# Attention, token mixer and experts on one core: local values as channel by token, a mask matmul, and pooled values divided after their matmul

## What was changed

The mask is put into PSUM by a matmul of an identity with the mask, and the local scores accumulate onto it. The local values are formed as channel by token: the window of v is loaded as weights (64 columns) and the turned local weights are streamed, where before the turned weights (32 columns) were loaded and v streamed. The five transposes of `spread`, and the copies x_nat and up on ACT, are gone. The pooled weights are no longer scaled on DVE; four matmuls with a constant matrix give four times their sum, plus a small term, on every output partition, and DVE takes its reciprocal and multiplies the pooled values by it. The sums of q over four tokens move from DVE to two additions on POOL. The small term of the local sum is a 39th column. Loops over the two heads are moved inside. The diff is cut to its core.

```diff
-UPC = LAST
+UPC, SUMC = 2 * P, 2 * P + LAST
+LCOL = 2 * SD
+NCH = 2 * ST
...
                 mixing = mix_steps(n // NP_ - 1)
-        if n < 2:
-            steps.append(("pool_qk", n + 1))
+        if n + 1 < UNITS:
+            steps.append(("pool_q", n + 1))
...
         if n < UNITS:
             steps.append(("pooled_exps", n))
-        if 2 <= n < UNITS - 1:
-            steps.append(("pool_qk", n + 1))
+        if n + 1 < UNITS:
+            steps.append(("pool_k", n + 1))
...
-        if n >= 2:
-            steps.append(("spread", n - 2))
-        if n < UNITS:
-            steps.append(("norm_pooled", n))
...
             def scores(n):
                 i, j, sc = n % NR, n % 2, score_banks(n)
-                pe.wait_ge(qk_summed, n + 1)
+                pe.wait_ge(q_sum, n + 1)
+                pe.wait_ge(k_sum, n + 1)
+                if n == 0:
+                    pe.wait_ge(consts_done, 1)
                 bank_free(("scores", n))
-                for h in range(2):
-                    half = slice(64 * h, 64 * h + D)
-                    for a in range(2):
+                for a in range(2):
+                    for h in range(2):
+                        half = slice(64 * h, 64 * h + D)
                         done = mm(psum[0:QD, sc[h], a * SD:(a + 1) * SD],
                                   qd[half, j, a * QD:(a + 1) * QD], kd[half, j, :], True, True)
                 done.then_inc(pool_scored, 1)
+                for h in range(2):
+                    mm(psum[:, sc[h], LCOL:LCOL + ST * WIN], identR[:, :], lmaskR[:, :], True, False)
                 for t in range(ST):
-                    for h in range(2):
-                        half = slice(64 * h, 64 * h + D)
-                        for r in range(rows(t) // GRP):
+                    for r in range(rows(t) // GRP):
+                        for h in range(2):
+                            half = slice(64 * h, 64 * h + D)
                             g, part = 4 * t + r, GRP * r + (64 * h if t == ST - 1 else 0)
-                            c0 = 2 * SD + t * WIN
+                            c0 = LCOL + t * WIN
                             done = mm(psum[part:part + GRP, sc[h], c0:c0 + WIN],
                                       q_in[half, i, g * GRP:(g + 1) * GRP],
-                                      k_in[half, i, g * GRP:g * GRP + WIN], True, True)
+                                      k_in[half, i, g * GRP:g * GRP + WIN], False, True)
                 done.then_inc(local_scored, 1)
...
             def turns(n):
                 j, t2 = n % 2, bank["T2", n]
-                pe.wait_ge(pp_norm, n + 1)
+                pe.wait_ge(*drained["scores", n])
...
-                pe.transpose(psum[0:D, T1, 0:P], p_loc[:, j, 8, :], ident[:, :])
-                for c in range(4):
-                    done = pe.transpose(psum[:, T0, c * P:(c + 1) * P],
-                                        p_loc[:, j, 2 * c:2 * c + 2, :].rearrange("p a b -> p (a b)"),
-                                        ident[:, :])
+                for h in range(2):
+                    last = slice(64 * h, 64 * h + 64)
+                    pe.matmul(psum[0:D, T1, last], p_loc[:, j, ST * h + ST - 1, :], ident[:, last],
+                              start=True, stop=True, skip_group_check=True)
+                for h in range(2):
+                    for c in range(2):
+                        at = ST * h + 2 * c
+                        done = pe.transpose(psum[:, T0, (2 * h + c) * P:(2 * h + c + 1) * P],
+                                            p_loc[:, j, at:at + 2, :].rearrange("p a b -> p (a b)"),
+                                            ident[:, :])
                 done.then_inc(local_turned, 1)
 
             def values(n):
                 j, i = n % 2, n % 2
-                pe.wait_ge(*drained["T0", n])
+                for t in ("T0", "T1", "T2"):
+                    pe.wait_ge(*drained[t, n])
                 pe.wait_ge(s_win[i], 16 * ST * (n // 2 + 1))
+                pe.wait_ge(v_sum, n + 1)
                 bank_free(("values", n))
                 for t in range(ST):
                     part, last_t = 64 * (t % 2), t == ST - 1
+                    for r in range(rows(t) // GRP):
+                        for h in range(2):
+                            c, col = (2 * h + t // 2, GRP * r) if not last_t else (4, 64 * h + GRP * r)
+                            o = t // 2 * P + GRP * r
+                            mm(psum[64 * h:64 * h + D, O0 + t % 2, o:o + GRP],
+                               v_win[part:part + WIN, i, 4 * (t // 2) + r, 64 * h:64 * h + D],
+                               pT_loc[part:part + WIN, j, c, col:col + GRP], True, True)
+                for kt in range(2):
                     for h in range(2):
-                        for r in range(rows(t) // GRP):
-                            c, col = (4 * h + t, GRP * r) if not last_t else (8, 64 * h + GRP * r)
-                            o = t // 2 * P + 64 * h
-                            done = mm(psum[GRP * r:GRP * (r + 1), O0 + t % 2, o:o + D],
-                                      pT_loc[part:part + WIN, j, c // 2, col:col + GRP],
-                                      v_win[part:part + WIN, i, 4 * (t // 2) + r, 64 * h:64 * h + D],
-                                      True, True)
+                        side = slice(64 * h, 64 * h + D)
+                        mm(psum[side, O1, UPC:UPC + SD], vd[:, n % NR, kt, side],
+                           pT_pool[0:QD, j, h, kt, :], kt == 0, kt == 1)
+                for kt in range(2):
+                    for h in range(2):
+                        side = slice(64 * h, 64 * h + D)
+
+                        k = slice(0, QD + 1 - kt)
+                        done = mm(psum[side, O0, SUMC:SUMC + SD], fours[k, :], pT_pool[k, j, h, kt, :],
+                                  kt == 0, kt == 1)
                 done.then_inc(valued, 1)
...
-            def spread(n):
-                j, i = n % 2, n % NR
-                pe.wait_ge(nat_done, n + 1)
-                pe.wait_ge(v_sum, n + 1)
-                for s in range(ST):
-                    m, t = rows(s), O0 if s < 4 else O1
-                    pe.transpose(psum[:, t, s % 4 * P:s % 4 * P + m], x_nat[0:m, s, :],
-                                 ident[0:m, 0:m])
-                for h in range(2):
-                    for kt in range(2):
-                        done = mm(psum[64 * h:64 * h + D, O1, UPC:UPC + SD],
-                                  vd[:, i, kt, 64 * h:64 * h + D], pT_pool[:, j, h, kt, :],
-                                  kt == 0, kt == 1)
-                done.then_inc(spread_done, 1)
...
-                sl = s_loc[:, n % 2, :, :]
+                sl = s_loc[:, n % 2, :, 0:WIN]
...
-                                              bias=nm[:, j, c:c + 1], scale=SC_POOL,
-                                              accum_out=sum_pool[:, j, c:c + 1])
+                                              bias=nm[:, j, c:c + 1], scale=SC_POOL)
...
-                    act.wait_ge(spread_done, n - 1)
-                copy(pT_pool[:, j, 1, :, :],
+                    act.wait_ge(valued, n - 1)
+                copy(pT_pool[0:QD, j, 1, :, :],
...
-            def values(n):
-                act.wait_ge(valued, n + 1)
-                if n:
-                    act.wait_ge(spread_done, n)
-                for o, tiles in ((0, slice(0, 4, 2)), (1, slice(1, 5, 2))):
-                    copy(x_nat[:, tiles, :],
-                         psum[:, O0 + o, 0:2 * P].rearrange("p (a d) -> p a d", a=2))
-                copy(x_nat[0:LAST, 4, :], psum[0:LAST, O0, 2 * P:3 * P]).then_inc(nat_done, 1)
-
-            def spread(n):
-                act.wait_ge(spread_done, n + 1)
-                if n > 1:
-                    act.wait_ge(*drained["values", n - 2])
-                copy(up[:, n % 2, :], psum[:, O1, UPC:UPC + SD], 1.0 / FACTOR).then_inc(up_done, 1)
...
-            def pool_qk(n):
+            def pool_k(n):
                 i, j = n % NR, n % 2
                 dve.wait_ge(s_qk[i], 32 * (n // NR + 1))
                 if n > 1:
                     dve.wait_ge(pool_scored, n - 1)
-                dve.tensor_reduce(qd[:, j, :], q_in[:, i, :].rearrange("p (a f) -> p a f", f=FACTOR),
-                                  AX.X, ALU.add)
                 dve.tensor_reduce(kd[:, j, :], k_in[:, i, REACH:REACH + S].rearrange(
-                    "p (a f) -> p a f", f=FACTOR), AX.X, ALU.add).then_inc(qk_summed, 1)
+                    "p (a f) -> p a f", f=FACTOR), AX.X, ALU.add).then_inc(k_sum, 1)
...
             def consts():
+                dve.memset(pT_pool[64:QD + 1, :, :, :, :], EPS)
                 dve.wait_ge(s_const, 32)
                 dve.tensor_copy(ident16[:, :], ident[:, :])
                 dve.tensor_copy(causal16[:, :], causal[:, :])
+                dve.tensor_copy(identR[:, :], ident[:, :])
+                dve.wait_ge(s_lmask, 16)
```

(140 more changed lines are left out.)

10 lines of the change are left out of this document (6 added, 4 removed).

## The program it belongs to

```python
# batch 4, 8 heads, 576 tokens, head_dim 64, factor 4; scale = 1 / sqrt(64)
def sm_attn(qq, kk, vv):
    s = scale * np.matmul(qq, kk.transpose(0, 1, 3, 2))
    s = s - np.max(s, axis=-1, keepdims=True)
    a = np.exp(s)
    a = a / (np.sum(a, axis=-1, keepdims=True) + 1e-09)
    return np.matmul(a, vv)
q_d = q.reshape(B, H, Sd, factor, D).mean(axis=3)      # the same for k_d, v_d
out_up = np.repeat(sm_attn(q_d, k_d, v_d), factor, axis=2)
mask = np.abs(pos[:, None] - pos[None, :]) < factor
scores = np.where(mask, scale * np.matmul(q, k.transpose(0, 1, 3, 2)), -1000000000.0)
scores = scores - np.max(scores, axis=-1, keepdims=True)
attn = np.exp(scores)
attn = attn / (np.sum(attn, axis=-1, keepdims=True) + 1e-09)
x = out_up + np.matmul(attn, v)                        # heads joined: 4 x 576 x 512
u = x + token mixing of x; then channel mixing, then the experts
```

## The kernel as it stood

| what | value |
|---|---|
| median of three runs | 805.13 us (804.0 to 808.89) |
| the profiled execution's own time | 809.06 us |
| its span in the trace | 806.8 us |
| mean granted TensorE clock | 0.968 |
| busy: PE, DVE, ACT, POOL | 762.3, 373.4, 271.7, 123.8 us |
| first stage | from 0 to about 200 us of the span |

### Profiler output for the unedited kernel

How to read it: one execution, slowest core, us unless ns; L and a number is a source line. 1 busy time by engine, 2 the same in 40 slices (tenths; PEclk the granted TensorE clock), 3 DMA queues, 4 the chain that set the end, 5 groups by cost and what they waited for, 6 DMA issues and landing times.

```text
span 806.8 us, 17479 instructions
## 1 busy us (share of the span) xinstructions
PE 762.3 (94%) x7392; PEld 684.8 (85%) x7392; DVE 373.4 (46%) x866; ACT 271.7 (34%) x808; POOL 123.8 (15%) x140
## 2 busy tenths in 40 slices
PE   3798988979999999999999999999999999999997
PEld 2676867868999999999999999988788788788776
DVE  5787685864452312131213112625645645644542
ACT  1654453444340302020112111124444444444441
POOL 3553232320020000000000000450200300200000
PEclk9999987979999999999999999999799999999997
DMA  7664342420300000000000000300000100100011
GB/s 228 170 200 138 98 149 77 124 65 2 132 26 2 1 2 1 2 1 1 1 1 2 1 1 1 105 1 2 1 1 2 53 7 1 41 20 1 15 46 59
DMA packets 34924, 35.81 MB, mean 44 GB/s; under 512 B 2656, under 2 KB 24352, under 8 KB 34848
## 3 DMA queue, kind: packets, MB, share of 16 engines
q1 hardware_dynamic: 34848, 34.72, 14.2%
HBM read 29.99 MB, written 4.72 MB: 43 GB/s over the span
## 4 chain that ended last, share of the span: by engine, by line
PE 79%; DVE 9%; issue 3%; ACT 3%; POOL 2%; DMA 2%; SPq 1%; DVEq 0%; ACTq 0%; POOLq 0%
PE psum L595 71%; PE psum L800 3%; PE psum L673 2%; PE psum L688 1%; PE psum L637 1%; DVE s_loc L1103 1%; PE psum L832 1%; DVE wc2l L1068 1%; POOL wpl L1330 1%; PE psum L645 1%; DVE nmx L1266 1%; DVE m_loc L1101 1%; DVE s_loc L1096 1%; DMA wt1l_raw<-w_tok 1%; SPq L522 1%
## 5 line engine op out<-in xcount | busy, mean ns | idle before, releaser
L965 ACT ACTIVATE hh<-psum 128x288 fp32r<-128x288 f32 x96 | 39.5, 411 | 244.9 <-PE psum L595 244.9
L595 PE MATMUL psum<-hh,wc2h 128*128 128x288 f32 x384 | 114.0, 297 | 1.0 <-DVE wc2l L1068 1.0
L595 PE MATMUL psum<-uh,wc1h 128*128 128x288 f32 x384 | 113.5, 296 | 0.0
L595 PE MATMUL psum<-hl,wc2h 128*128 128x288 f32 x384 | 113.3, 295 | 0.0
L595 PE MATMUL psum<-uh,wc1l 128*128 128x288 f32 x384 | 113.1, 294 | 0.0
L595 PE MATMUL psum<-ul,wc1h 128*128 128x288 f32 x384 | 113.0, 294 | 0.0
L595 PE MATMUL psum<-hh,wc2l 128*128 128x288 f32 x384 | 112.9, 294 | 0.0
L1156 DVE SCALAR_TENSOR_TENSOR hl<-psum,hh 128x288 fp32r<-128x288 f32 x96 | 43.9, 457 | 109.2 <-ACT hh L965 109.2
L1011 ACT ACTIVATE p_e<-psum,nmx 128x128 f32<-128x128 f32 (+4 forms) x80 | 45.6, 570 | 92.0 <-DVE nmx L1266 92.0
L595 PEld LDWEIGHTS psum<-hh,wc2h 128*128 128x128 f32 x384 | 71.9, 187 | 1.9 <-issue 1.7
L595 PEld LDWEIGHTS psum<-hh,wc2l 128*128 128x128 f32 x384 | 72.3, 188 | 0.0
(11 more groups left out here) (158 smaller groups left out, 1734.2 us busy)
## 6 DMA issues: line engine op xcount, KB each, us to landing
v_win<-v SPq DMA_DIRECT2D x64, 80.0 KB
k_in<-kT SPq DMA_DIRECT2D x16, 291.0 KB, 4.2
q_in<-qT SPq DMA_DIRECT2D x16, 288.0 KB, 3.1
v_rows<-v SPq DMA_DIRECT2D x32, 144.0 KB
out<-outs SPq DMA_DIRECT2D x16, 256.0 KB, 2.0
wc1l_raw<-w_ch SPq DMA_DIRECT2D x12, 256.0 KB, 3.3
wc2l_raw<-w_ch SPq DMA_DIRECT2D x12, 256.0 KB, 4.9
wpl_raw<-w_proj SPq DMA_DIRECT2D x4, 386.0 KB, 4.6
```

The lines of the kernel that those rows point to most:

```text
L595: return pe.matmul(o, lhsT, rhs, start=first, stop=last, skip_group_check=True)
L965: act.activation(hh[:, m, :], psum[:, bank["ch1", b, z, m], 0:HALF], ACT.Relu).then_inc(hh_done, 1)
```

## A guess before measuring

No single engine was taken to set the first stage's pace; about 1 us gained in each of six early and six or so DVE-paced mixed units made 12 us, giving 793 us, between 778 and 808.

## Measured

Slower: a run takes 0.57% more time than it did.

| kernel | median | ratio to before | 95% interval |
|---|---|---|---|
| before (20 runs beside it) | 804.9 us | | |
| after (20 runs) | 809.56 us | 1.0057 | 1.0035 to 1.0078 |

The forecast was 793 us, between 778 and 808. The change made the kernel slightly slower, by 4.7 us of medians. The profiled execution of the changed kernel took 809.3 us, with a span of 807.4 us. That of the kernel before took 809.06 us, 4 us more than its median, so the two traces differ by only 0.2 us in all: they show where time moved, and the medians show the result. Ratios here come from fast runs alone with their intervals and are not quotients of two medians, from which they differ by up to 0.2%.

A forecast was written before the change was run, and what follows sets the result against it.

The forecast's parts named there:

- net DVE gives back about 1 us per unit: Attention units: DVE loses scaling (0.85 us), sums of q (0.73) and more, gains a long reciprocal; about 1 us net less.
- six early units and six mixed ones: First stage: six units before token mixing and six or so DVE-paced units with it each gain about 1 us.
- The estimate of the reciprocal itself: DVE in each unit: a reciprocal of 144 elements, at 8 ns an element from two short ones, takes 1.3 us.
- about level, 0 to 0.5 us more per unit: PE in each attention unit: transposes go, sum and mask matmuls come; its work grows by 0 to 0.5 us.
- the four terms: PE per unit: sums like pooled values (0.72 us), mask at most 0.5, wider loads unsized, five transposes gone (0.80).
- The one left without a size: PE's local values: 72 loads, filling 0.89 us, go from 32 to 64 columns and may stretch; no amount given.
- The way to the other side: Wider loads double (0.9 us in 16 units), sums add PE work, reciprocal holds DVE: near 815 us; over 1% slower, 0.12.

## Afterwards

### Why the prediction was wrong

It forecast 793 us, 12 us faster; 809.6 us was measured, 4.7 us slower.

**The main cause is the new division of the pooled values.** It forms the sums with four matmuls, and DVE takes a reciprocal of 144 elements and a product before a unit is finished. With it the kernel took 1.0057 of the time before (1.0035 to 1.0078). With no division at all it took 791.7 us, or 0.9859 (0.9804 to 0.9914), so the new division costs 2.0% of 804.5 us, 16 us. With the old scaling put back and the rest of the change kept it took 796.0 us, or 0.9907 (0.9871 to 0.9943): the change without its new division is a gain. What the old scaling itself costs is not settled, since the last two intervals overlap. Left out alone, the sum matmuls gave back 0.7% and the long reciprocal 1.0%.

**Where the step failed.** The prediction added up DVE's work: it lost more than it gained, so "net DVE gives back about 1 us per unit", and this was counted as time in six early units and six mixed ones. As an amount it was about right, 373.4 to 351.6 us of busy time is 1.4 us for each of 16 units. But in the traces the six early units lost 7.6 us, where 6 were to be gained, and the mixed ones gained 4.5, where 6 were. The work that left DVE and the work that came stand in different places. The old scaling stood in DVE's list behind the sums of k that the next scores read; with it put back, an early unit took 9.44 us at the 1.2 GHz level with no wait for DVE. The new matmuls, reciprocal and product stand in the way from one unit's values to the sums of k of the next unit: with them an early unit is 10.26 us of TensorE and then 1.03 us of waiting for DVE. In mixed units TensorE waits in the same way for steps of the mixing that stand behind them in DVE's list: without any division its idle time there fell from 9.5 to 2.7 us and its work by 7.3, at about the same clock. The estimate of the reciprocal itself, 1.3 us from two short ones, was somewhat high; it took 1.06.

**The early units were not paced by DVE.** The prediction counted 1 us gained in each of six. Before, four of them took 39.04 us, in which TensorE worked for 33.12, and the profile puts none of the rest down to DVE. After, they took 45.94 us with 41.37 of work: the loss is TensorE's added work, 2.06 us a unit, of which about half is the sum matmuls, and the new waits for DVE only took the place of old ones. TensorE ran there at the 1.2 GHz level: the eight transposes of the pooled weights took 1.18 us early and 0.67 later in the kernel after. So each added matmul cost 1.7 to 1.8 times what it cost in a mixed unit (sums 1.10 against 0.60 us, mask 0.67 against 0.40), and the sum was made of durations from a mixed unit at 150 us.

**TensorE's work was "about level, 0 to 0.5 us more per unit".** In an early unit it grew by 2.1 us. In a mixed one the four terms are sums 0.60, mask 0.40, wider loads 0.43 and transposes - 0.73, which is 0.7 more. The terms that were given held in a mixed unit: sums 0.60 (0.72 forecast) and mask 0.40 (at most 0.5). The one left without a size was the wide loads: they made the local values 0.43 us longer in a mixed unit and 1.0 in an early one, and with loads of 32 columns (half of the channels left out) the kernel came back by 0.8%, from 1.0057 to 0.9977.

**The way to the other side was named nearly right.** It had wider loads, added sums and a long reciprocal ending near 815 us; what it missed is that DVE need not stay as busy for that. It is enough that the reciprocal stands between two steps of TensorE.

**Not settled.** The mask matmul, the dropped transposes and the sums of q on POOL were not isolated; with the old division the scores wait up to 1.65 us for the sums of q. Between the start of the seventh unit's scores and the channel mixing the changed kernel was 4.5 us shorter than before, with 5.7 us less idle time and 1.2 us more work. The clock column there reads 0.98 instead of 0.89, and how much of the gain is the clock's was not shown. As an estimate: from 80 to 200 us the column reads 0.97 after and 0.88 before, which is about 22 us less at the lower level (0.50). There the eight transposes of the pooled weights took 1.18 us instead of 0.67, so these 22 us may be worth up to 9 us, more than the whole gain. Moving DVE's last step of a unit later in its list took the early wait away and gave 1.0042 (1.0013 to 1.0072), no clear gain, but its profiled execution had a lower clock (0.86 from 80 to 200 us).

### What to carry to other kernels

Work that goes from one engine to another is judged by where it stands between two steps of the engine that sets the pace, not by the sum of busy times: DVE lost 22 us of work here and the kernel got slower. Before a normalisation is put after its matmul, ask how large its reciprocal becomes and who waits for it: here 4 columns of row sums became 144 columns, in a loop, and that cost 16 us. And price added matmuls in the stretch in which they will run, at the pace that their neighbours have there.

### What the runs showed of the hardware

**A low clock that the clock column does not show.** Between 20 and 60 us the kernel after has TensorE busy for 36.37 of 40 us and a granted clock of 1.00, but its series take nearly twice as long as later: scores 1.16 us against 0.64, sums 1.10 against 0.60. That is the 1.2 GHz level, as a run shows in which the column did tell it: with the old scaling put back it reads 0.50 from 50 to 60 us, and there the eight transposes of the pooled weights take the same 1.18 us as in the kernel after at 50.86 us (0.67 later).

```profile
50.00:60.00 10.00, 8.43 (x162) 6.59 (x157) 5.15 (x13) 4.47 (x15) 6.71 (x8) 0.50 0.61 191
...
53.54 1.18 PE L644 MATMUL psum<-ident,p_pool 72*72 72x72 f32 x8
```

In the kernel after TensorE stayed at the lower level, busy as it was, until about 80 us; the durations drop just after eight 128-column transposes of U that took 1.97 us. In the kernel before they drop near 74 us (the local values take 1.05 us instead of 1.49), rise again in an idle time of 2.17 us that ends at 77.70, and drop again near 81 us, within a series of 256-column matmuls whose length goes from 0.41 to 0.28 us. With DVE's last step moved later the upper level came at about 35 us already, with the old scaling put back at about 42, and both lost it again within about 10 us. The Trainium skill, "TensorE: Matmul & The Clock Gate", Part 1, says that the default state is throttled and that activity releases it. The start of this trace agrees with the first half (1.18 us for the eight transposes that later take 0.67). The second half the stretch from 20 to 60 us does not show: TensorE was busy for 36.37 of its 40 us and stayed at the lower level.

**Loads go by their columns.** With equal counts of instructions the local values took 2.41 us with loads of 64 columns and 1.35 with 32, at the lower clock level. The Trainium skill, "TensorE: Matmul & The Clock Gate", section "LDWEIGHTS (loading the stationary operand)", says that a load's time goes by its columns and not its rows; this run agrees on the columns, and the rows were 38 in both.

**A long reciprocal is dear.** From 10 to 144 elements a partition it went from 217 to 1058 ns, 6.3 ns an element by these two sizes, while the product of the same 144 took 0.31 us in all. The Trainium skill, "VectorE: DVE Perf Modes", section "First, the fixed hardware budget", says that the reciprocal is an iterative divide with a repeat count of 8. Here it took 3.4 times as long as the product, and no run tests the repeat count.
